# The second head's rows of each pair loaded through ScalarE's DMA queue

## The diff under test

The load of the second head's rows of alpha, k and q (48 partitions of each) is issued by ScalarE, in its own program, with the same waits for the buffers; SyncE issues those of the first head. v and all stores stay with SyncE. In step i of the pairs the new call `refill_second(i)` stands behind `scan_state` and `place` and ahead of `compare`, so on ScalarE it follows `mask_late`, while SyncE's `refill` stands at the end of the step. The first pair's load is one function, called by both engines: each loads its head's alpha, k and q of the first three chunks and then those of the last three. The loads of pair 1 and pair 2's alpha rows that precede the program are split in the same way.

```diff
@@ pair_step
             if i == JUDGED_AT:
                 do.place()
+        do.refill_second(i)
         for n in compared_in(i):
             do.compare(n)
@@ layer
+    def load_first_pair(eng, g):
+
+        for chunks, a_sem, k_sem, q_sem in ((AHEAD, first_a_got, first_k_got, first_q_got),
+                                            (BEHIND, got_a[0].sem, got_k[0].sem, got_q[0].sem)):
+            cols = columns(chunks, CHUNK)
+            eng.dma_start(a_in[0][half_of(g), columns(chunks, SPAN)], a_first[half_of(g), columns(chunks, SPAN)]).then_inc(a_sem, 16)
+            eng.wait_ge(pads, 1)
+            eng.dma_start(k_in[0][loaded_rows(g, 0), cols], k_rows[g, :, cols]).then_inc(k_sem, 16)
+            eng.wait_ge(pads, 2)
+            eng.dma_start(q_in[0][loaded_rows(g, 0), cols], q_rows[g, :, cols]).then_inc(q_sem, 16)
@@ sync
         def rows(tiles, source, got, n):
-            for g in range(2):
-                sp.dma_start(tiles[n % len(tiles)][loaded_rows(g, n), :], source[2 * n + g, :, :]).then_inc(got[n % len(tiles)].sem, 16)
+
+            sp.dma_start(tiles[n % len(tiles)][loaded_rows(0, n), :], source[2 * n, :, :]).then_inc(got[n % len(tiles)].sem, 16)
...
-        load_first_a(AHEAD, first_a_got)
-        sp.wait_ge(pads, 1)
-        load_first_k(AHEAD, first_k_got)
-        load_first_a(BEHIND, got_a[0].sem)
-        load_first_k(BEHIND, got_k[0].sem)
+        load_first_pair(sp, 0)
         sp.wait_ge(pads, 3)
         rows(a_in, a_rows, got_a, 1)
@@ scalar
+        def rows(tiles, source, got, n):
+
+            act.dma_start(tiles[n % len(tiles)][loaded_rows(1, n), :], source[2 * n + 1, :, :]).then_inc(got[n % len(tiles)].sem, 16)
+
+        def refill_second(i):
+            if 1 <= i and i + 1 < PAIRS:
+                q_done.done(act, i - 1)
+                rows(q_in, q_rows, got_q, i + 1)
+            if i + 3 < PAIRS:
+                if i == 0:
+                    act.wait_ge(later_pads, 2)
+                before_done.done(act, i - 1)
+                measured.done(act, i - 1)
+                rows(a_in, a_rows, got_a, i + 3)
+            if i + 2 < PAIRS:
+                k_done.done(act, i)
+                rows(k_in, k_rows, got_k, i + 2)
+
...
-        for chunks, sem in ((AHEAD, first_a_got), (BEHIND, got_a[0].sem)):
-            cols = columns(chunks, SPAN)
-            act.dma_start(a_in[0][half_of(1), cols], a_first[half_of(1), cols]).then_inc(sem, 16)
-        act.wait_ge(pads, 2)
-        for chunks, sem in ((AHEAD, first_q_got), (BEHIND, got_q[0].sem)):
-            cols = columns(chunks, CHUNK)
-            for slot in range(2):
-                act.dma_start(q_in[0][loaded_rows(slot, 0), cols], q_rows[slot, :, cols]).then_inc(sem, 16)
+        load_first_pair(act, 1)
+        act.wait_ge(pads, 3)
+        rows(a_in, a_rows, got_a, 1)
+        act.wait_ge(pads, 4)
+        rows(k_in, k_rows, got_k, 1)
         act.wait_ge(dve_const, 3)
         act.activation(unused[:, :], state_decay[0][:, 0, ENTERED:], ACT.Copy)
         act.wait_ge(one, 1)
         for u in range(2, 4):
             act.activation(a_in[u][:, :], ones[:, 0:1].broadcast_to([P, PACKED]), ACT.Copy).then_inc(later_pads, 1)
+        act.wait_ge(pads, 5)
+        rows(q_in, q_rows, got_q, 1)
+        act.wait_ge(later_pads, 1)
+        rows(a_in, a_rows, got_a, 2)
```

More of the change, by code:

```diff
@@ L220 @@
 PLACES = """refill_piece score scan_after scale_k spread cap by_token inside scan_before scale_q mask mask_late select added
-scan_state high bring keep low theta_high theta_low compare waves refill judge place divert decide store store_late halve hold turn lower theta angle sines
+scan_state high bring keep low theta_high theta_low compare waves refill refill_second judge place divert decide store store_late halve hold turn lower theta angle sines
 product round_z fill load load_first load_weight spare prepare mix sums end send join front gate split back_ff fetch""".split()
@@ L1079, in _ @@
         act.wait_ge(dve_const, N_DVE_CONST)
-        program(act, Work(by_token=by_token, mask_late=mask_late, keep=keep, spread=spread, cap=cap, high=high, theta_high=theta_high, compare=compare, waves=waves,
+        program(act, Work(refill_second=refill_second, by_token=by_token, mask_late=mask_late, keep=keep, spread=spread, cap=cap, high=high, theta_high=theta_high, compare=compare, waves=waves,
                           halve=halve, hold=hold, sines=sines, round_z=round_z, load_weight=load_weight, spare=spare,
```

## What the kernel has to compute

```python
for t in range(S):
    state = alpha[:, :, t, :, None] * state + np.einsum('bhd,bhe->bhde', k[:, :, t], v[:, :, t])
    y[:, :, t] = np.einsum('bhd,bhde->bhe', q[:, :, t], state)
...
theta = x @ w_theta
y = w_tok_r @ (x * cos(theta)) + w_tok_i @ (x * sin(theta))     # over tokens, per batch
u = x + y
x = u + relu(u @ w_ch)
...
h = relu(x @ w_in)
gate = sigmoid(conv over 3 tokens of h with conv_w)
out = (h * gate) @ w_out
```

## Where the time went without the edit

| what | value |
|---|---|
| median of 3 runs | 539.85 us |
| the profiled execution | 539.48 us, span 537.8 us |
| TensorE busy, of the span | 527.6 us (98%) |
| VectorE busy | 443.5 us (82%) |
| ScalarE busy | 289.9 us (54%) |
| GpSimd busy | 76.4 us (14%) |
| mean granted TensorE clock | 0.994 of full |

### Profiler output for the unedited kernel

How to read it: one execution, slowest core, us unless ns; L and a number is a source line. 1 busy time by engine, 2 the same in 40 slices (tenths; PEclk the granted TensorE clock), 3 DMA queues, 4 the chain that set the end, 5 groups by cost and what they waited for, 6 DMA issues and landing times.

```text
span 537.8 us, 11751 instructions
## 1 busy us (share of the span) xinstructions
PE 527.6 (98%) x4116; PEld 520.3 (97%) x4116; DVE 443.5 (82%) x800; ACT 289.9 (54%) x609; POOL 76.4 (14%) x70
## 2 busy tenths in 40 slices
PE   6999999999999999999999999999999999999997
PEld 6899998999999999999999999999999999999997
DVE  7899997899897677776696878899898889889884
ACT  5788787766544353343444643556455554545353
POOL 7788886100000000000000000000000000000000
PEclk9799999999999999999999999999999999999999
DMA  8999998394302110302045001202020201201011
GB/s 210 233 285 264 234 241 248 102 317 154 113 30 89 29 55 16 104 28 68 15 111 185 0 24 67 88 2 88 1 88 0 88 33 55 66 22 45 1 45 44
DMA packets 34364, 52.29 MB, mean 97 GB/s; under 512 B 3633, under 2 KB 24497, under 8 KB 34321
## 3 DMA queue, kind: packets, MB, share of 16 engines
q1 hardware_dynamic: 31504, 47.69, 30.7%
q10 hardware_dynamic: 2816, 4.03, 2.2%
HBM read 37.55 MB, written 14.16 MB: 96 GB/s over the span
## 4 chain that ended last, share of the span: by engine, by line
PE 96%; DVE 1%; POOL 1%; DMA 1%; issue 0%; ACT 0%; SPq 0%; POOLq 0%
PE y_bank L1457 28%; PE y_bank L1516 19%; PE theta_bank L1503 9%; PE x_bank L1503 9%; PE theta_bank L1444 7%; PE y_bank L1487 7%; PE weighed L1361 5%; PE x_sum L1326 4%; PE x_sum L1339 4%; PE turned L1348 2%; PE x_bank L1432 1%; DMA a_in<-in_a_rows 1%; PE turned L1366 1%; DVE after L1111 0%; DVE before L1123 0%
## 5 line engine op out<-in xcount | busy, mean ns | idle before, releaser
L1516 PE MATMUL y_bank<-first_w,z 128*128 128x384 f32 x576 | 109.5, 335 | 0.0
L1516 PEld LDWEIGHTS y_bank<-first_w,z 128*128 128x128 f32 x576 | 101.2, 188 | 0.0
L1457 PE MATMUL y_bank<-first_w,z 128*128 128x384 f32 x432 | 78.0, 337 | 0.1
L1457 PE MATMUL y_bank<-rest_w,z 128*128 128x384 f32 x432 | 76.8, 336 | 0.0
L1457 PEld LDWEIGHTS y_bank<-first_w,z 128*128 128x128 f32 x432 | 74.5, 188 | 0.3 <-issue 0.3
L1457 PEld LDWEIGHTS y_bank<-rest_w,z 128*128 128x128 f32 x432 | 74.7, 188 | 0.0
L1040 ACT ACTIVATE out_rows<-theta_bank 128x386 f32<-128x386 f32 x32 | 15.8, 494 | 50.9 <-PE theta_bank L1503 50.9
L1276 DVE TENSOR_SCALAR x_rows<-out_rows,taps 128x384 f32<-128x384 f32 x64 | 26.8, 419 | 19.5 <-ACT out_rows L1040 19.4
L1444 PE MATMUL theta_bank<-theta_w,x_t 128*128 128x384 f32 x216 | 41.6, 335 | 0.0
L1283 DVE SCALAR_TENSOR_TENSOR z_full<-out_rows,taps,x_rows 128x384 f32<-128x384 f32 x64 | 39.6, 619 | 2.3
L1279 DVE SCALAR_TENSOR_TENSOR x_rows<-out_rows,taps,x_rows 128x384 f32<-128x384 f32 x64 | 39.6, 619 | 2.3
(11 more groups left out here) (130 smaller groups left out, 984.0 us busy)
## 6 DMA issues: line engine op xcount, KB each, us to landing
v_in<-in_v_tokens SPq DMA_DIRECT2D x16, 288.0 KB, 5.0
x_in<-x_scratch SPq DMA_DIRECT2D x24, 192.0 KB, 2.6
a_in<-in_a_rows SPq DMA_DIRECT2D x30, 146.2 KB, 5.0
k_in<-in_k_rows SPq DMA_DIRECT2D x30, 144.0 KB, 4.6
q_in<-in_q_rows SPq DMA_DIRECT2D x30, 144.0 KB, 4.9
y<-x_all SPq DMA_DIRECT2D x7, 576.0 KB, 3.2
u_scratch<-u_sum ACTq DMA_DIRECT2D x6, 576.0 KB, 3.5
u_first<-u_scratch SPq DMA_DIRECT2D x4, 577.5 KB, 4.3
```

The costliest lines, as they stand in the source:

```text
L1457: ins = pe.matmul(y_bank[2 * d + half][:, 0:HALF], z[s % 2][part][zp][:, d * P:(d + 1) * P], mixing_w(part, wp, s)[:, half_tokens(half)], ...
L1516: ins = pe.matmul(out_bank[half][t][:, 0:MODEL], g[k % 4][gp][:, t * P:(t + 1) * P], out_w[wp][f], start=f == 0 and i == 0, stop=f == FF_T ...
```

## A guess before measuring

The prediction took TensorE to bound the kernel in the stage of head pairs, with loads gating only the beginning. It summed 539.85 - 0.5 + 0.7 to about 540.0 us, no difference, with a range of 537.0 to 545.0 us.

## Measured

New time over old: 1.0144, so slower.

The changed kernel takes 547.62 us (median of 6 runs, 543.37 to 550.91) against 539.40 us (median of 6, 538.14 to 540.76): a ratio of 1.0144, 95% interval [1.0093, 1.0195]. It is slower by 8 us, and its runs spread over 7.5 us where those of before spread over 2.6 us. The profiled execution took 548.84 us.

The account below looks back on a forecast made before the run.

Parts of the forecast that it names:

- loads gate only the beginning: Sixteen head pairs: nobody waits for SyncE in the steady stretch, so relieving it of about 1.4 us per pair gains nothing there.
- The gain at the beginning: Start, pair 1's alpha rows: both halves issued side by side, saving 0.3 to 0.9 us, likely 0.5 us.
- The cost on ScalarE: Pairs: ScalarE issues about 1.4 us of transfers per pair, mostly hidden beside activations; 0.5 to 1 us for all.
- the strongest way to slower: Issues not overlapping activations: each of 14 pairs 0.7 us longer, about 549 us; slower by over 0.5% had chance 0.23.
- Two issues in 0.98 us: SyncE's issuing: two issues take 0.98 us together, counted as about 0.47 us each.

## Review

### Why the prediction was wrong

**The main cause.** The prediction was 540.0 us, no difference; the measured times are 547.62 us against 539.40 us. While the pairs are worked the 16 DMA engines are full, and with two loaded queues instead of one the loads take longer. A load takes 6.1 to 7.6 us from issue to landing instead of 4.5 to 5.0 us. In 52 to 80 us the kernel before moves 238 GB/s at a DMA share of 1.02; the changed kernel moves 208 GB/s at a share of 1.05. The buffers do not hide that, and TensorE, which hardly ever stood still, pauses seven times for 7.34 us (once for 0.52 us before). Five of the pauses, 4.14 us, end with GpSimd's scaling of q, and GpSimd waits 6.5 us in all for q rows (0.4 us before); at the first of them the trace shows the rows landing 1.46 us late. The other two, 3.20 us, most likely are TensorE waiting for its own instructions, which come through the same DMA engines; that was read from the transfer records and not tested. The rest, some 1.7 us, is mostly matmuls at a lower clock behind the longest pause (0.50 of full in 93 to 96 us).

The Trainium skill (DMA: Bandwidth & Descriptors, Rules for kernel authors) says that spreading transfers over several issuing engines does not help bandwidth, since all run on the same 16 DMA engines and interleave, and that it only saves issue time. By that rule the time would be unchanged; the trace agrees that nothing is gained, but shows later landings and in 52 to 80 us a loss of bytes per second, and the measurement decides.

**What shows it.** With all 41 of the steps' issues in place but ScalarE's k and q rows cut to 48 of 768 columns from pair 4 on, the DMA share was 0.78 and the kernel took 540.52 us. With all loads on SyncE's queue and the same number of nearly empty transfers issued by ScalarE, it took 540.14 us. With the k rows of both heads on ScalarE's queue and the rest on SyncE's, it took 543.16 us. In the first of these the second queue still carried the alpha rows. In this case the loss came only with both: a second queue that carries weight, and engines with no room left.

**The step that failed.** The prediction held that loads gate only the beginning, since nobody waited for one later, and that moving them to another queue was therefore worth nothing in the steady stretch: it put the transfers themselves at zero there. What stands in its place is measured: 6.8 us more of pauses on TensorE, with the lower clock behind the longest of them. The same loss (547.62 us) came with the beginning left as before and only the steady loads split. That nobody waited was true of the kernel before. It did not follow that there was slack: the table of stretches had the DMA share at 0.96 and 0.92 in 38 to 52 us with 272 and 258 GB/s, and in 52 to 80 us it was 1.02. The prediction used the full engines only to trim a gain at the beginning, and gave its cost side no term for transfers that land later.

**The gain at the beginning: not there.** Half a microsecond was expected from issuing both halves of pair 1's alpha rows side by side. They were issued so, at 4.26 and 4.56 us, but the second landed at 10.21 us instead of 9.39 us, while other rows were under way in both queues; that these held it up is likely and was not tested by itself. Pair 1 reached TensorE 0.81 us later, at 15.98 us. Much of that is the one execution: in two other kernels with the same split beginning it was 15.17 and 15.30 us, and in five with the beginning of before 14.39 to 15.17 us. So the gain is not seen in any, and the size of the loss is uncertain. It matters little: with the beginning as before and only the steps split, the kernel took 547.62 us.

**The cost on ScalarE: right.** The prediction took 0.5 to 1 us for issuing, mostly hidden behind running activations, and named the failure of that overlap (549 us) as the strongest way to slower. The overlap is there: with the same number of nearly empty transfers issued by ScalarE and all loads on SyncE the kernel took 0.8 us more (540.14 against 539.34 us, 0.3 to 2.1 us by the interval), and ScalarE still idled 0.70 us ahead of its spread. (Two issues in 0.98 us are 0.49 us each and not 0.47 us, which changes nothing.) The time came out close to the 549 us for another reason than the one named with it.

**Other explanations.** ScalarE's k rows are issued 2.3 us ahead of SyncE's. Moved to the end of the step, the kernel took 544.83 us, and GpSimd waited 7.9 us for q rows, not less. The order is not the main cause; a share of it is not ruled out. Nor does ScalarE issue the q rows too late, because its issue stands behind its own work: from pair 7 on it comes 2.2 to 2.4 us after GpSimd has freed the buffer, and in the kernel before SyncE issued the same rows 1.8 to 4.4 us after.

**What stays open.** Why transfers take longer when two loaded queues share full engines was not found. The packets of 3072 bytes took 210 ns before and 254 and 234 ns in the two queues of the changed kernel (52 to 80 us), but the records do not say where that time goes. Nor is the loss of bytes per second steady: in 38 to 52 us the changed kernel moved 269 GB/s against 265 before, and yet the first pause, of 1.34 us, falls there. Whether TensorE's own instructions came late was not tested. Nor was it separated how much of the loss comes from the two halves of one tile arriving by different queues.

### What to carry to other kernels

That no engine waits for a load does not say that the loads have room: look at the DMA share and the GB/s of the stretch, and where the share is near 1, treat the queues as part of the bottleneck and leave the loads in one until a run shows otherwise. With room on the DMA engines (a share of 0.78) the second queue did no harm here; whether it pays where the issuing itself is the limit, no run here shows. ScalarE could issue beside its activations at little cost (0.8 us for 41 transfers). When TensorE stops in the middle of a step and the profile names nothing, look at the instruction packets among the transfers. And when an experiment adds a tile, add it behind all others, and look in which stage the time was lost before believing the total.

### What the runs showed that was not expected

- With 384 bytes per partition put ahead of the work tiles, the 384-column matmuls of the later stages took 338 to 340 ns instead of 335 to 337 ns, at a mean granted clock of 0.993 against 0.994, and the kernel took 544.57 us; with the same tile behind all others 335 to 337 ns and 540.14 us. Which tile's place matters was not looked for.
- The changed kernel spreads over 543.37 to 550.91 us, while the kernel before, the one with short rows and the one with nearly empty transfers (its tile behind all others) spread over 1.9 to 3.7 us.
- With two loaded queues the same loads moved at 189, 208, 209 and 227 GB/s in four kernels (52 to 80 us, shares of 0.99 to 1.05), against 238 GB/s with one; in 38 to 52 us all five moved 264 to 269 GB/s.
- Six pauses of TensorE in four kernels, 0.80 to 2.14 us long and in the middle of a step, ended 1.3 to 1.7 us after a 16,384-byte instruction packet landed, always at the same three places of its program. With one queue, or with the short rows, the packet was there 2.2 us or more before TensorE came to these places, and there was no pause.
